# A recurrence beside two expert layers on one core: y from the state and the turn of the state on 64x64 tiles, z on 32-column tiles

### Which function is being tuned?

```python
def _attn_ref(r, k, v, w, a, b):
    for t in range(S):
        kt, vt, rt = (k[:, :, t], v[:, :, t], r[:, :, t])
        wt, at, bt = (w[:, :, t], a[:, :, t], b[:, :, t])
        y[:, :, t] = np.einsum('bhd,bhde->bhe', rt, state)
        Sa = np.einsum('bhde,bhe->bhd', state, at)
        state_decay = state * wt[:, :, None, :] - np.einsum('bhd,bhe->bhde', Sa, bt)
        state = state_decay + np.einsum('bhd,bhe->bhde', vt, kt)
    return y

def _moe_ref(x, w1, w2, w3, w_out):
    return ((x @ w1) * (x @ w2) @ w3) @ w_out     # 320 -> 1024 -> 1024 -> 320

def _moe2_ref(x, w_in, w_out):
    h = np.maximum(x @ w_in, 0.0)                 # 320 -> 2048
    return h * h @ w_out                          # -> 320
```

### Which lines change?

The r operand loses its block form and its zeros (and with them four clearing instructions at the start). The products of y from the state, and those that turn the state, are done per head with 40 rows in and 40 columns out, on the quarter of the array given by the head's rows and by its output partitions. Heads of even pairs go to the first bank, those of odd pairs to the second bank, and there the two heads of a pair are exchanged in their output partitions. The output partitions are put right again when the banks are read, which splits each of the two reads in three: VectorE first scales the even pairs' y (first bank) while ScalarE copies the odd pairs' state (second bank), then they change banks. z is made with two products of 32 output columns in place of each one of 64.

```diff
-        self.rbd = [sb(f"rbd{x}", [P, X, 2, C]) for x in range(2)]
+        self.rT = [sb(f"rT{x}", [P, X, C]) for x in range(2)]
...
+        def crosswise(n, x, q, lo, cols):
+            odd = x % 2
+            at = lo + x // 2 * cols
+            return (its_first, its_second)[odd](n)[half_rows(q ^ odd, D), at:at + cols]
+
+        def its_y(n, x, q):
+            return crosswise(n, x, q, 0, C)
+
+        def its_state(n, x, q):
+            return crosswise(n, x, q, X // 2 * C, D)
+
+        def uncrossed(n, lo, cols):
+            def part(bank, rows):
+                return bank[rows, lo:lo + X // 2 * cols].rearrange("e (x t) -> e x t", x=X // 2)
+
+            yield slice(0, E), part(its_first(n), slice(0, E))
+            for q in range(2):
+                yield half_rows(q, D), part(its_second(n), half_rows(1 - q, D))
...
-        clears = [*rbd, *spare, *zv, *sT, *st]
+        clears = [*zv, *sT, *st]
...
-                        last = nc.tensor.matmul(its_z(n)[half_rows(q), x * D:(x + 1) * D], azk[half][rows, x, q, :],
-                                                zv[half][rows, x, q, :], start=True, stop=True)
+                        for at in range(2):
+                            mine = slice(BLK * at, BLK * (at + 1))
+                            last = nc.tensor.matmul(its_z(n)[half_rows(q)][mine, x * D:(x + 1) * D],
+                                                    azk[half][rows, x, q, mine], zv[half][rows, x, q, :],
+                                                    start=True, stop=True)
...
-                                                    rbd_of(n)[rows, x, q, :], start=True, stop=True)
+                                                    rT_of(n)[rows, x], start=True, stop=True)
...
-                        nc.tensor.matmul(its_first(n)[half_rows(q, D), x * C:(x + 1) * C], st[half][0:E, x, :],
-                                         rbd_of(n)[0:E, x, q, :], start=x == 0, stop=False, skip_group_check=True)
+                        rows = half_rows(q, D)
+                        nc.tensor.matmul(its_y(n, x, q), st[half][rows, x, :], rT_of(n)[rows, x],
+                                         start=x < 2, stop=False, skip_group_check=True)
...
-                        last = nc.tensor.matmul(its_first(n)[half_rows(q, D), x * C:(x + 1) * C], bk_row[half][:, x, q, :],
-                                                ruv[:, q, x, :], start=False, stop=True, skip_group_check=True)
+                        last = nc.tensor.matmul(its_y(n, x, q), bk_row[half][:, x, q, :], ruv[:, q, x, :],
+                                                start=False, stop=True, skip_group_check=True)
...
-                        last = nc.tensor.matmul(its_second(n)[rows, x * D:(x + 1) * D], sT[n % 2][0:E, x, :],
-                                                ident[0:E, rows], start=True, stop=True)
+                        last = nc.tensor.matmul(its_state(n, x, q), sT[n % 2][rows, x, :], ident[rows, rows],
+                                                start=True, stop=True)
...
-                if n < OPENING:
-                    act.wait_ge(cleared, n + 1)
-                else:
+                if n >= OPENING:
                     act.wait_ge(y_made, n - 3 if n < OPENING + 2 else n - 1)
...
-                    nc.scalar.copy(rbd_of(n)[kept(q), :, q, :], by_pair(n, kept(q))[:, :, 1, :]).then_inc(r_apart, 1)
+                    nc.scalar.copy(rT_of(n)[kept(q)], by_pair(n, kept(q))[:, :, 1, :]).then_inc(r_apart, 1)
...
-                nc.scalar.copy(st[n % 2][0:E], by_head(its_second(n), slice(0, E))).then_inc(st_copied, 1)
+                even, *odd = uncrossed(n, X // 2 * C, D)
+                for rows, product in odd:
+                    last = nc.scalar.copy(st[n % 2][rows, 1::2, :], product)
+                last.then_inc(odd_st_copied, 1)
+                act.wait_ge(even_y_scaled, n + 1)
+                rows, product = even
+                nc.scalar.copy(st[n % 2][rows, 0::2, :], product).then_inc(st_copied, 1)
...
-                dve.wait_ge(y_made, n + 1)
+                dve.wait_ge(turned_state if n + 2 < WINDOWS else y_made, n + 1)
                 wait(dve, y_stored[n % 2], 64 * (n // 2))
-                nc.vector.tensor_tensor(y_out[n % 2][0:E], by_head(its_first(n), slice(0, E), C), decay[n % 4][0:E, :, 0:C],
-                                        ALU.mult).then_inc(y_scaled, 1)
+                even, *odd = uncrossed(n, 0, C)
+                rows, product = even
+                nc.vector.tensor_tensor(y_out[n % 2][rows, 0::2, :], product, decay[n % 4][rows, 0::2, 0:C],
+                                        ALU.mult).then_inc(even_y_scaled, 1)
+                if n + 2 < WINDOWS:
+                    dve.wait_ge(odd_st_copied, n + 1)
+                for rows, product in odd:
+                    last = nc.vector.tensor_tensor(y_out[n % 2][rows, 1::2, :], product, decay[n % 4][rows, 1::2, 0:C],
+                                                   ALU.mult)
+                last.then_inc(y_scaled, 1)
```

More of the change, by code:

```diff
@@ L121, in attention_with_experts @@
         w_raw, ar_raw, bk_raw, uv, zv = inputs.w_raw, inputs.ar_raw, inputs.bk_raw, inputs.uv, inputs.zv
-        azk, rbd, sT, st, zeros = inputs.azk, inputs.rbd, inputs.sT, inputs.st, inputs.zeros
+        azk, rT, sT, st, zeros = inputs.azk, inputs.rT, inputs.sT, inputs.st, inputs.zeros
         loaded_w, loaded_ar, loaded_bk = inputs.loaded_w, inputs.loaded_ar, inputs.loaded_bk
@@ L151, in attention_with_experts @@
         with ExitStack() as first:
-            spare = [first.enter_context(nc.sbuf_tensor(f"rbd{x}", [P, X, 2, C], F32)) for x in (2, 3)]
+            spare = [first.enter_context(nc.sbuf_tensor(f"rT{x}", [P, X, C], F32)) for x in (2, 3)]
         xT_hi = sb("xT_hi", [P, 3, TOK], F32R)
@@ L186, in attention_with_experts @@
         masked_ruv, y_scaled = sem("masked_ruv"), sem("y_scaled")
+        even_y_scaled, odd_st_copied = sem("even_y_scaled"), sem("odd_st_copied")
         r_apart, x_copied, blocks_copied, u0_copied, rows_copied = (
@@ L238, in by_head, with rT_of @@
             return bank[rows, 0:X * cols].rearrange("t (x d) -> t x d", x=X)
-        def rbd_of(n):
-            return spare[n - 2] if 2 <= n < OPENING else rbd[n % 2]
+        def rT_of(n):
+            return spare[n - 2] if 2 <= n < OPENING else rT[n % 2]
+        def crosswise(n, x, q, lo, cols):
[12 more added lines that the diff above has]
+                yield half_rows(q, D), part(its_second(n), half_rows(1 - q, D))
         def half_rows(q, count=DP):
```

### Where does the old version spend its time?

One profiled execution on the slowest core, in us unless ns is written; L12 is line 12 of the kernel. 1 busy time (PEld: TensorE's weight loads), 2 busy tenths in 40 slices (PEclk: granted clock), 3 DMA queues, 4 the chain that ended last, 5 costly groups with the idle time before them and its releaser, 6 DMA issues.

```text
span 1038.9 us, 32125 instructions
## 1 busy us (share of the span) xinstructions
PE 1000.0 (96%) x13312; PEld 843.7 (81%) x13312; DVE 633.5 (61%) x1005; ACT 414.5 (40%) x788; POOL 460.9 (44%) x1531
## 2 busy tenths in 40 slices
PE   5998989999899999999999999999999999999998
PEld 5776767778798888898888888888898888887797
DVE  6877356777776666666567567467567565442343
ACT  3443434455443344443344443344434344332332
POOL 4777764527437336346346346255355255100000
PEclk8988989999999999999999999999999999999999
DMA  9963566667886774757665757765658744555552
GB/s 173 181 145 77 159 138 191 171 169 210 227 227 192 162 167 128 185 149 185 153 159 136 188 138 204 153 141 153 168 145 204 166 116 128 170 179 174 169 165 76
DMA packets 267407, 169.33 MB, mean 163 GB/s; under 512 B 199680, under 2 KB 229376, under 8 KB 267264
## 3 DMA queue, kind: packets, MB, share of 16 engines
q1 hardware_dynamic: 267264, 167.29, 63.7%
HBM read 141.03 MB, written 26.21 MB: 161 GB/s over the span
## 4 chain that ended last, share of the span: by engine, by line
PE 79%; DVE 4%; ACT 2%; issue 1%; ACTq 0%; DVEq 0%
PE aside L862 32%; PE moe_bank L949 17%; PE moe_bank L934 8%; PE both L761 3%; PE both L826 2%; PE both L836 2%; PE both L723 2%; PE both L840 2%; PE both L753 2%; PE both L804 2%; PE both L736 1%; PE both L812 1%; PE both L786 1%; PE both L849 1%; PE both L706 1%
## 5 line engine op out<-in xcount | busy, mean ns | idle before, releaser
L665 POOL TENSOR_TENSOR inv_tmp<-blk,inv 128x60 f32<-128x60 f32 (+24 forms) x744 | 210.1, 282 | 369.4 <-DVE blk L1460 312.5
L669 POOL TENSOR_TENSOR inv<-inv,inv_tmp 128x60 f32<-128x60 f32 (+24 forms) x744 | 235.4, 316 | 58.3
L949 PE MATMUL moe_bank<-v_ring,h_hi 128*128 128x320 f32 x768 | 175.7, 316 | 0.0
L862 PE MATMUL aside<-xT_hi,w_ring 128*128 128x512 f32 x480 | 150.2, 410 | 2.2 <-DVE h_lo L1528 1.5
L862 PE MATMUL aside<-x2T_hi,w_ring 128*128 128x512 f32 x480 | 148.1, 405 | 4.2 <-DVE h_lo L1528 4.1
L1538 DVE SCALAR_TENSOR_TENSOR aside<-aside,left 128x512 f32<-128x512 f32 x96 | 66.9, 696 | 122.1 <-ACT left L1247 122.1
L949 PEld LDWEIGHTS moe_bank<-v_ring,h_hi 128*128 128x128 f32 x768 | 127.8, 188 | 5.4
L1528 DVE TENSOR_TENSOR h_lo<-aside,h_hi 128x512 fp32r<-128x512 f32 x144 | 97.4, 676 | 51.1 <-ACT h_hi L1239 50.2
L1239 ACT CAST h_hi<-aside 128x512 fp32r<-128x512 f32 x144 | 84.6, 588 | 95.0 <-DVE aside L1538 49.8
L949 PE MATMUL moe_bank<-v_ring,h_lo 128*128 128x320 f32 x384 | 118.6, 309 | 0.0
L1247 ACT ACTIVATE left<-aside 128x512 f32<-128x512 f32 x96 | 57.4, 598 | 116.4 <-PE aside L862 116.3
(11 more groups left out here) (147 smaller groups left out, 1495.7 us busy)
## 6 DMA issues: line engine op xcount, KB each, us to landing
w_ring<-gate_rows SPq DMA_DIRECT2D x40, 640.0 KB, 4.7
w_ring<-win_rows SPq DMA_DIRECT2D x40, 640.0 KB, 4.0
v_ring<-wout_rows SPq DMA_DIRECT2D x80, 320.0 KB, 3.0
v_ring<-fold_rows SPq DMA_DIRECT2D x48, 320.0 KB, 4.2
gate_rows<-w_ring SPq DMA_DIRECT2D x8, 640.0 KB, 5.9
win_rows<-w_ring SPq DMA_DIRECT2D x8, 640.0 KB, 3.8
wout_rows<-v_ring SPq DMA_DIRECT2D x16, 320.0 KB, 5.5
stage<-in_moe_w SPq DMA_DIRECT2D x8, 512.0 KB
```

Of the source, the lines that this page charges most:

```text
L665: nc.gpsimd.tensor_tensor(tmp, x[:, j, 0:j].unsqueeze(2).broadcast_to([P, j, X - lo]), mine[:, j:j + 1, lo:X].broadcast_to([P, j, X - lo]) ...
L669: nc.gpsimd.tensor_tensor(mine[:, 0:j, lo:X], mine[:, 0:j, lo:X], tmp, ALU.add).then_inc(solve, 1)
L862: last = nc.tensor.matmul(bank(use), w, x, start=n == 0, stop=n == len(terms) - 1)
L949: last = nc.tensor.matmul(bank(f"o{s}")[:, 0:M], h[at % RING][:, s * P:(s + 1) * P], weights[:, rest * M:(rest + 1) * M], start=f == 0 and ...
```

### How long did it take before?

| | |
|---|---|
| time, median of 3 runs | 1039.91 us (1038.43 to 1043.80) |
| the profiled execution | 1040.6 us, its span 1038.9 us |
| PE (TensorE matmul) busy | 1000.0 us, 96% |
| DVE (VectorE) busy | 633.5 us, 61% |
| POOL (GpSimd) busy | 460.9 us, 44% |
| ACT (ScalarE) busy | 414.5 us, 40% |
| chain that ended last, PE's share | 79% |

### Faster or slower?

Run time went down by 0.59%.

| | before | after |
|---|---|---|
| time, median of 10 runs | 1040.12 us (1034.77 to 1043.80) | 1033.30 us (1029.85 to 1035.96) |
| ratio after / before | | 0.9941, 95% interval 0.9926 to 0.9957 |
| span of the profiled execution | 1038.9 us | 1031.4 us |
| PE busy | 1000.0 us | 989.3 us |
| DVE busy | 633.5 us | 648.9 us |

The kernel became 0.6% faster, 7 us of the 13 us that were forecast; 1033.3 us lies inside the range.

The account below looks back on a forecast made before the run. TensorE was taken to bound the kernel, busy 1000.0 of 1038.9 us. With 16 us less on TensorE and 3 us allowed for VectorE's delays, 13 us net, it predicted 1027 us, range 1017 to 1038.

Parts of the forecast that it names:

- 16 us less on TensorE: TensorE's queue over the whole kernel: cheaper products of y from the state and the state's turn were to save 16 us.
- The price of z: z's products on TensorE: double to 1408 at 18 ns each, 25.6 us against 25.9 us, so no gain expected.
- y from the state: TensorE's 704 products of y from the state: from 34 to 18 ns each on quarters, saving about 11 us.
- The state's turn: TensorE's 640 products turning the state: from 24.5 to 18 ns each, saving about 4 us.
- The exchange of banks: VectorE and ScalarE reading y and state: end about 1 us later, near 535.2 us; TensorE needs the banks at 537.44.
- The 3 us allowed for VectorE's delays: Expert steps: later VectorE can delay one here and there, for which 3 us was allowed.
- The strongest way to the other side: Whole kernel: handover delays and dearer z products give about 1055 us; chance of slower by over 0.5% was 0.08.
- the handover in each window: Between VectorE and ScalarE: holds back the expert steps behind it by 1 us in each of 24 windows.
- dearer z products: z on TensorE: the doubled products, still using all rows, cost 23 ns rather than 18, 7 us in all.

### Why was the forecast right in its direction and twice too large?

**The main cause.** The change takes 0.5 to 0.6 us off each steady window, in which experts and recurrence alternate, and the opening, the four windows before them, gives a third of it back. Averaged over two profiles of each kernel, 18 steady windows went from 715.1 to 705.3 us, 9.9 us less, and the four opening windows from 104.3 to 107.6 us, 3.3 us more. Before and behind them 1.7 us were gained. The measured medians are 1040.1 and 1033.3 us. The forecast had 13 us in 24 windows, 0.54 us in each; the steady windows gave 0.55 us, so what is missing is missing in the opening.

**The step that failed: the opening was counted as a gain.** The forecast priced a product once and multiplied by all of them: 16 us less on TensorE over 24 windows, the opening's four included, with the argument that TensorE is 96% busy. A share of the whole span says nothing of the opening. There GpSimd's inverses set the pace: the turns of inverses 1 and 2 start at 67.7 and 91.8 us before and at 68.0 and 91.9 us after. With GpSimd's inverses cut to one of eight columns of heads in those windows, the opening of the kernel before fell from 103.4 to 91.3 us, which shows that it had been the pace. Moving the two VectorE steps that TensorE visibly waited for left the kernel before at 0.998 of its time (0.9969 to 1.0): the waits went over to the inverse (4.6 us). A shorter queue of products in such a stage becomes waiting.

**Waiting can cost more than itself.** GpSimd's pace can explain why nothing was gained in the opening, but not the loss: with the inverses cut to one of eight columns there, the changed kernel was no faster than the kernel before with the same cut (0.9913 and 0.9899 of the time of before), its 18 steady windows 9.6 us shorter and its opening 9.5 us longer (100.8 against 91.3 us). A wait and two pauses of 1.1 to 1.4 us are new in it, and behind the pauses the granted clock falls from 2.4 to 1.2 GHz: 0.60 of full speed from 95 to 105 us, where the kernel before has 1.00. At that clock groups of four products go from 1.34 to 2.50 us. The Trainium skill (TensorE: Matmul & The Clock Gate, Part 1) says that TensorE's clock is halved after it has been idle and comes back with activity; the rows here agree in the direction, but in this kernel a wait of 1.1 us for y of window 0 had no fall behind it, and with only y and the state changed one of 1.2 us at the same place had.

**What stays open.** How the loss divides between the parts is not shown. In single profiles with the inverses cut, z's split alone and y with the state alone each made the opening 5 us longer. By the medians it is about 4 us for z's split, about 1 us for y with the state and about 11 us for both, each within 3 to 4 us. Nor is it shown that the old form in the opening would win the 3.3 us back: with it, and the new form from the first steady window on, the kernel took 1031.2 us, ratio 0.9934 (0.9914 to 0.9953), which can't be told from the change's own 0.9941, with an opening of 104.8 us in its one profile. The openings of single profiles vary by 1.8 us without any edit, and a second kernel with the old opening had 106.5 us. That GpSimd's pace hides part of the loss in the full kernels is how I read the difference between 3.3 and 9.5 us; no run shows it.

**The price of z: right in the sum, wrong in both terms.** I expected nothing from z, because I took the 18 ns of a 40 x 64 product for the price of any product on a part of the array. z's products cost 11 ns of queue each (64 in 0.73 us), so z's slot, the time from its first product to the first of the next group, fell by 0.31 us a window, 7 us in 24. Costs that I had not seen take this back. With only the z part the kernel took 1040.05 us, ratio 1.0015 (0.9999 to 1.0032); without it the change had 0.9946 (0.9924 to 0.9968) against 0.9941 with it. One cost is the tile shape, next. Another lies in the opening: without the split it took 105.2 us in its one profile, with it 108.3 and 106.8 us. The third comes with 768 more products: groups now stop in single windows, at places that the program fixes. The reads of window 18 take 1.3 to 1.8 us in all nine profiles with the split, those of windows 6 and 15 up to 2.1 us in some of them, and 1.09 us in the profiles without it. (Another stop, of 1.5 to 4.0 us in window 6, is in all profiles, with and without the split, so such stops are not the split's alone.) Nothing that the profile shows releases these stops, and the queue that brings instructions has 112 packets where it had 106. I read them as TensorE waiting for its instructions; that the stops at the reads come with the added products is shown, that it is their fetching is only argued from these numbers. What the split is worth in the 18 steady windows is known only roughly, 0 to 3 us: kernels with the same code there differed by up to 2.5 us.

**Shapes that take turns.** A group is dearer by 0.11 to 0.14 us when the next group of products has another tile shape: the state's update 0.63 to 0.74 us with z's new shape behind it, y from bk_row 0.89 to 1.03 us. With the two halves of y exchanged, so that the state's products stand beside the turn, which has their shape, they fell from 0.59 to 0.48 us and that kernel reached 0.9902 of the time of before (0.9876 to 0.9927), of which the exchange explains 1 to 3 us. The Trainium skill (TensorEngine Tiling (Array Packing), Key Properties) says that "Changing tiling mode (not just tile) drains the TensorE"; these rows agree. For bk_row's 0.14 us another reason stays open, that the new layout puts two products in a row on the same columns: its group stayed at 1.03 us when the halves were exchanged, with another shape again behind it. Over 24 windows the two dearer groups cost about 6 us, an estimate from these slots, and the forecast had nothing for them. That the steady windows gave just what was forecast is luck in part: 7 us of z that nobody counted on stand against these 6 us.

**What held.** y from the state: forecast 11 us by busy time; measured 0.34 us of slot in a window, 8 us in 24 (a third change of shape is in it already). The state's turn: forecast 4 us, measured 0.27 us a window, 6 us in 22. The exchange of banks between VectorE and ScalarE was forecast to end near 535.2 us of its window without holding TensorE, 1 us later than before; in the same window of the changed kernel it ended 2.1 us before it was needed, and 0.8 us later than before if counted from the start of the state's turn. In the 18 steady windows TensorE's waits for VectorE were 5.6 us before and 5.7 us after. The 3 us allowed for VectorE's delays in steady windows were not spent there; the longer read of y did harm only in the opening, where the next group wants the bank at once: TensorE waited 2.2 us for y of window 0 where it had waited 1.5.

**The strongest way to the other side** named the handover in each window and dearer z products. Neither took place: the handover made TensorE wait in no steady window, and z's products were cheaper than assumed.

### What carries over to other kernels?

Price a change stage by stage: before multiplying a saving by all its windows, look at what ends the waits of each stage, and count nothing where another engine sets the pace. In such a stage a new wait of 1 us on TensorE can cost several, when the work behind it runs at half clock, as it did behind some of these waits and not behind others. Put groups with the same tile shape next to each other, and count the instructions that a finer tiling adds as well as the array time it saves: the fastest full versions here kept y and the turn on quarters, with equal shapes adjacent (1026.5 us), or also with z unsplit and the old form in the opening (1028.7 us). By their ratios, 0.9902 and 0.9889, the two can't be told apart.

### What did the hardware show that was not expected?

- Products of 40 moving columns on a quarter or a 32-column part of the array go through the queue at 11 to 14 ns each (64 in 0.73 us, 32 in 0.44 us), those of 64 moving columns at 17 to 18 ns (64 in 1.09 us, 32 in 0.59 us). On tiles that small more moving columns cost more, so the price is not one fixed sum for an instruction. Larger tiles are dearer: with 128 rows and 40 moving columns a product takes 20 ns with 40 stationary columns (32 in 0.63 us) and 32 ns with 64 (32 in 1.04 us).
- A change of tile shape between two groups costs 0.11 us (two pairs of groups), perhaps 0.14 us (a third, where another reason stays open).
- Long runs of short products stop now and then for 0.2 to 4.0 us with no releaser in the profile, mostly at the same places of the program from one execution to the next.
- The 18 steady windows of the kernel before took 714.3 to 715.7 us in five profiles, two of them with lighter inverses in the opening and one with two moves there; with y and the state alone changed they took 708.2 us in one profile and 705.7 us in another with the same code in these windows. The opening varied by up to 1.8 us in 104, with its falls of the clock.
